# Reordering the first tile's side work and the division between two MLPs in a fused attention + MLP kernel

### What is the reference?

```python
kv_pool = kv.reshape(B, H // r, r, W // r, r, C).mean(axis=(2, 4))   # r = 4
k = v = kv_pool.reshape(B, -1, C) @ w_sr
s = (1.0 / np.sqrt(C)) * (q @ k.transpose(0, 2, 1))
a = np.exp(s - s.max(-1, keepdims=True))
a /= a.sum(-1, keepdims=True) + 1e-09
x = a @ v
h = x @ w_in
x = (np.maximum(h, 0.0) + alpha * np.minimum(h, 0.0)) @ w_out
h = x @ w_in2
return (h * (1.0 / (1.0 + np.exp(-1.702 * h)))) @ w_out2
```

### Which lines change?

Three things are altered.

1. Ahead of tile 0: on TensorE the last keys and values are made before the first tile's fifth scores, whose sixth follow at once; the fourth and fifth scores of tile 1 come later, the fifth behind the transposes of the maxima. ScalarE spreads its casts of the up weights among its other steps, and the last one goes behind the exponentials.
2. In tile 0: the low parts of the first down weights are made by GpSimd and not by VectorE, between its other weight splits. VectorE's three steps for tile 1's maxima go from before hidden chunk 3 to behind chunks 3, 4 and 6, and the inverse sums from behind chunk 5 to behind chunk 7.
3. In every tile: `divide` writes the product of PSUM and the inverse sums, rounded, straight to `y_hi`; a second multiplication writes the unrounded product back to its PSUM bank, from which `y_lo` is subtracted. TensorE does the hi passes of two chunks before it needs the lo part.

```diff
-    FIRST_SUMS_AT = 5
+    FIRST_SUMS_AT = 7
-    DOWN_LO_AT = {1: 1, 3: 2, 4: 3}
+    FIRST_MAX_AT = (3, 4, 6)
@@ GpSimd
+            def first_down_lo(i):
+                pool.wait_ge(down0_hi_made, i + 1)
+                nc.gpsimd.tensor_tensor(down_lo[0][:, piece(i)], w_raw[1][:, piece(i)], f32(down_hi[0][:, piece(i)]),
+                                        ALU.subtract).then_inc(down0_lo_made, 1)
             for i in range(PIECES):
                 first_down_alpha(i)
                 first_down_weighed(i)
-                if i >= 1:
+                if 1 <= i < PIECES - 1:
                     first_up_lo(i)
+            first_down_lo(0)
+            first_up_lo(PIECES - 1)
+            first_down_lo(1)
             second_up_lo(0)
+            first_down_lo(2)
             second_up_lo(1)
+            first_down_lo(3)
             subtract_max(0)
@@ ScalarE
             keys_values_hi(KC - 1)
+            first_up_hi(0)
             scores_to_sbuf(0, 3)
-            first_up_hi(0)
+            first_up_hi(1)
             scores_to_sbuf(0, 4)
-            for i in range(1, PIECES):
-                first_up_hi(i)
+            first_up_hi(2)
             max_to_sbuf()
...
             first_down_hi(0)
+            first_up_hi(3)
             attended_hi(0)
@@ VectorE
             def divide(t):
                 dve.wait_ge(y_complete, t * 2 + 1)
                 dve.wait_ge(inv_in, t * DMA + DMA)
-                nc.vector.tensor_tensor(y_full[:], ps_y1[:], inv_sb[:], ALU.mult).then_inc(y_made, 1)
+                nc.vector.tensor_tensor(y_hi[:], ps_y1[:], inv_sb[:], ALU.mult).then_inc(y_hi_made, 1)
+                dve.wait_ge(y_hi_made, t + 1)
+                nc.vector.tensor_tensor(ps_y1[:], ps_y1[:], inv_sb[:], ALU.mult).then_inc(y_made, 1)
                 dve.wait_ge(y_made, t + 1)
-                nc.vector.tensor_copy(y_hi[:], y_full[:]).then_inc(y_hi_made, 1)
-                dve.wait_ge(y_hi_made, t + 1)
-                nc.vector.tensor_tensor(y_lo[:], y_full[:], f32(y_hi[:]), ALU.subtract).then_inc(y_split, 1)
+                nc.vector.tensor_tensor(y_lo[:], ps_y1[:], f32(y_hi[:]), ALU.subtract).then_inc(y_split, 1)
...
-                    if first(t) and f in DOWN_LO_AT:
-                        first_down_lo(DOWN_LO_AT[f])
+                    if first(t) and f in FIRST_MAX_AT:
+                        token_max(0, FIRST_MAX_AT.index(f))
...
             first_sums_turned()
-            first_down_lo(0)
-            relu_lo(0, 0)
-            chunk_max(0, 3)
-            chunk_max(0, 4)
-            relu_lo(0, 1)
-            chunk_max(0, 5)
-            token_max(0, 0)
-            first_down_lo(DOWN_LO_AT[1])
-            relu_lo(0, 2)
-            token_max(0, 1)
-            token_max(0, 2)
+            for f in range(LAG):
+                relu_lo(0, f)
+                chunk_max(0, 3 + f)
             tile(0, True, True)
@@ TensorE
+            def first_ups(t, m):
+                up_hi_passes(t, m, 0)
+                up_hi_passes(t, m, 1)
+                up_lo_pass(t, m, 0)
+                up_lo_pass(t, m, 1)
...
-                for f in range(CH):
-                    if score and f == 1:
+                first_ups(t, 1)
+                for f in range(2, CH):
+                    if score and f == 2:
                         pe.wait_ge(q_split, t + 3)
                     up(t, 1, f)
...
             scores(0, 2)
+            keys_values(KC - 1)
             first_scores(4)
-            keys_values(KC - 1)
+            first_scores(KC - 1)
             scores(0, 3)
-            first_scores(KC - 1)
-            scores(0, 4)
...
             step.then_inc(max0_turned, 1)
+            scores(0, 4)
             pe.wait_ge(col_max_done, 1)
...
-            for f in range(LAG):
-                up(0, 0, f)
+            first_ups(0, 0)
+            up(0, 0, 2)
```

More of the change, by code:

```diff
@@ L119, in attention_mlp_kernel @@
         exp_sum = sb("exp_sum", [P, TOK])
-        y_full = sb("y_full", [P, TOK])
+        q0_raw = sb("q0_raw", [P, TOK])
         a_hi = sb("a_hi", [P, A_RING, TOK], F32R)
@@ L158, in attention_mlp_kernel @@
         kv_slots += [kv_raw[:, i].rearrange("p k w -> p (k w)") for i in range(KV_RING)]
-        q0_raw, q0_hi, q0_lo = y_full, y_hi, y_lo
+        q0_hi, q0_lo = y_hi, y_lo
         running_max0, max_row0 = exp_sum, max_sb
@@ L728, in weights_lo @@
                                         ALU.subtract).then_inc(a_split, 1)
[L730 to L733, removed]
             def relu_lo(t, f):
@@ L911, in attend, with up_hi_passes @@
                 pass_lo(ps_x[:], v_hi[:, c, :], a_lo[:, c % A_RING, :], c == KC - 1).then_inc(attended, 1)
-            def up(t, m, f):
-                src_hi, src_lo = ((x_hi, x_lo), (y_hi, y_lo))[m]
+            def up_hi_passes(t, m, f):
+                src_hi = (x_hi, y_hi)[m]
                 if first(t) and f % (CH // PIECES) == 0:
@@ L919, in up, with up_lo_pass @@
                 passes_hi(ps_h[:, f % RING, :], up_hi[m][:, cols(f)], up_lo[m][:, cols(f)], src_hi[:], True)
+            def up_lo_pass(t, m, f):
+                src_lo = (x_lo, y_lo)[m]
                 if f == 0:
@@ L922, in up @@
                 pass_lo(ps_h[:, f % RING, :], up_hi[m][:, cols(f)], src_lo[:], True).then_inc(up_done, 1)
+            def up(t, m, f):
+                up_hi_passes(t, m, f)
+                up_lo_pass(t, m, f)
+            def first_ups(t, m):
[3 more added lines that the diff above has]
+                up_lo_pass(t, m, 1)
             def down(t, m, f):
```

### What does the profiler show before the change?

The page is one execution under the profiler, slowest core; times in us unless marked ns, Lnnn a source line. Parts: engine busy times, 40 slices in busy tenths (PEclk is TensorE's granted clock), DMA queues, the critical chain, the costliest instruction groups (busy, mean ns, idle before and its releaser), DMA issues.

```text
span 1298.8 us, 19668 instructions
## 1 busy us (share of the span) xinstructions
PE 1284.1 (99%) x5657; PEld 1054.1 (81%) x5657; DVE 984.5 (76%) x1740; ACT 909.0 (70%) x1574; POOL 412.6 (32%) x319
## 2 busy tenths in 40 slices
PE   7999999999999999999999999999999999999998
PEld 5778888888888888888888888888888888888886
DVE  6897877867778778687787786877867868778765
ACT  5767777777667776777777767777777667776765
POOL 4645224053151340522504315224053151340400
PEclk9999999999999999999999999999999999999999
DMA  9000000001000000000000100001001000000000
GB/s 380 20 17 25 25 8 32 16 16 32 8 24 24 8 32 8 24 24 16 24 24 8 32 8 24 24 8 32 16 16 32 8 24 24 8 24 8 17 17 9
DMA packets 17935, 36.81 MB, mean 28 GB/s; under 512 B 3456, under 2 KB 3584, under 8 KB 17280
## 3 DMA queue, kind: packets, MB, share of 16 engines
q1 hardware_dynamic: 17632, 36.54, 8.5%
q10 hardware_dynamic: 288, 0.07, 0.0%
HBM read 30.22 MB, written 6.39 MB: 28 GB/s over the span
## 4 chain that ended last, share of the span: by engine, by line
PE 97%; DVE 2%; DMA 1%; SPq 0%; ACT 0%; issue 0%; DVEq 0%
PE ps_y L848 14%; PE ps_y L844 14%; PE ps_y L845 14%; PE ps_h L848 13%; PE ps_h L844 13%; PE ps_h L845 13%; PE ps_x L848 2%; PE ps_s L844 2%; PE ps_x L844 2%; PE ps_x L845 2%; PE ps_s L848 2%; PE ps_s L845 2%; DMA down_full<-kvT 1%; PE ps_y L903 0%; SPq L310 0%; DVE running_max L651 0%
## 5 line engine op out<-in xcount | busy, mean ns | idle before, releaser
L737 DVE SCALAR_TENSOR_TENSOR g_lo<-ps_h,g_hi 128x512 fp32r<-128x512 f32 x384 | 262.6, 689 | 189.0 <-ACT g_hi L528 183.7
L380 POOL TENSOR_TENSOR s_sb<-s_sb,max_sb 128x512 f32<-128x512 f32 x138 | 178.4, 1328 | 685.4 <-DMA max_sb<-max_row 685.4
L532 ACT ACTIVATE g_full<-ps_h 128x512 f32<-128x512 f32 x384 | 229.8, 599 | 189.5 <-PE ps_h L848 178.8
L528 ACT ACTIVATE g_hi<-ps_h 128x512 fp32r<-128x512 f32 x384 | 226.3, 596 | 152.3 <-PE ps_h L848 151.8
L848 PE MATMUL ps_y<-g_lo,down_hi 128*128 128x512 f32 x768 | 299.1, 389 | 2.2 <-DVE g_lo L737 2.2
L844 PE MATMUL ps_y<-g_hi,down_hi 128*128 128x512 f32 x768 | 299.0, 389 | 0.0
L845 PE MATMUL ps_y<-g_hi,down_lo 128*128 128x512 f32 x768 | 298.7, 389 | 0.0
L747 DVE TENSOR_TENSOR g_lo<-g_full,g_hi 128x512 fp32r<-128x512 f32 x384 | 264.8, 695 | 42.3 <-ACT g_hi L536 35.7
L848 PEld LDWEIGHTS ps_y<-g_lo,down_hi 128*128 128x128 f32 x768 | 144.2, 188 | 33.2 <-DVE g_lo L737 3.1
L845 PEld LDWEIGHTS ps_y<-g_hi,down_lo 128*128 128x128 f32 x768 | 144.2, 188 | 30.0
L392 POOL TENSOR_TENSOR exp_sum<-exp_sum,s_sb 128x512 f32<-128x512 f32 x92 | 140.1, 1523 | 89.4 <-ACT s_sb L509 88.8
(11 more groups left out here) (172 smaller groups left out, 1717.5 us busy)
## 6 DMA issues: line engine op xcount, KB each, us to landing
inv_sb<-inv_row SPq DMA_DIRECT2D x24, 256.0 KB, 3.1
outT<-out_sb SPq DMA_DIRECT2D x24, 256.0 KB, 2.0
q_raw<-qT SPq DMA_DIRECT2D x23, 256.0 KB, 2.7
max_sb<-max_row SPq DMA_DIRECT2D x23, 256.0 KB, 3.1
w_raw<-kvT SPq DMA_DIRECT2D x4, 512.0 KB, 5.4
kv_raw<-kvT SPq DMA_DIRECT2D x4, 512.0 KB, 11.7
g_full<-kvT SPq DMA_DIRECT2D x2, 512.0 KB, 7.7
down_full<-kvT SPq DMA_DIRECT2D x2, 512.0 KB, 9.4
```

The lines of the kernel that those rows point to most:

```text
L380: nc.gpsimd.tensor_tensor(s_sb[:, c, :], s_sb[:, c, :], max_sb[:], ALU.subtract).then_inc(diff_done, 1)
L528: nc.scalar.activation(g_hi[:, f % RING, :], ps_h[:, f % RING, :], ACT.Relu).then_inc(act_done, 1)
L532: nc.scalar.activation(g_full[:, f % RING, :], ps_h[:, f % RING, :], ACT.Gelu_apprx_sigmoid).then_inc(act_done, 1)
L737: nc.vector.scalar_tensor_tensor(g_lo[:, f % RING, :], ps_h[:, f % RING, :], 0.0, f32(g_hi[:, f % RING, :]), ALU.max, ALU.subtract).then_i ...
```

### How long did it take before?

| what | value |
|---|---|
| median of 3 runs | 1300.91 us |
| the profiled execution, its own time | 1300.55 us |
| its span in the profile | 1298.8 us |
| TensorE busy | 1284.1 us (99%) |
| VectorE busy | 984.5 us (76%) |
| ScalarE busy | 909.0 us (70%) |
| GpSimd busy | 412.6 us (32%) |
| granted TensorE clock | 9 in all 40 slices (9 is 90% or more) |

### What happened to the run time?

Run time stayed within half a per cent, up by 0.24%.

The changed kernel took 1303.89 us (median of 10 runs, 1303.08 to 1305.55), against 1300.70 us for the kernel before (10 runs, 1300.63 to 1301.08). The ratio is 1.0024, with a 95% interval of 1.0016 to 1.0033: slower by 3.2 us. The profiled execution took 1303.97 us, with a span of 1302.2 us against 1298.8 us.

The account below looks back on a forecast made before the run. TensorE was taken to bound the kernel, busy 1284.1 of 1298.8 us. Savings of 1.0 + 2.2 + 1.15 + 0.2 less 1.2 gave about 3.4 us, hence 1297.5 us, between 1296.0 and 1299.5.

Parts of the forecast that it names:

- Keys and first maxima sooner: Ahead of tile 0: last keys start about 0.8 us sooner and the maxima begin about 1.0 us earlier, saving 1.0 us.
- Waits for g_lo gone in tile 0: In tile 0: VectorE loses four down splits, so g_lo comes in time for the down products, saving 2.2 us.
- The wait at tile 1's first attention product: At tile 1's first attention product: maxima finish later relative to TensorE, giving a new wait of 1.2 us.
- Division in tile 0: In tile 0's division: waits of 0.9 and about 0.25 us go, saving 1.15 us.
- Last tile: In the last tile: y_hi comes about 0.45 us sooner, y_lo about 0.27 later, saving about 0.2 us.
- The loop: In the looped tiles: the later first lo pass delays the first gelu by 0.46 us, which its slack should hold.
- The rival that the prediction named: In 22 loop tiles: delay not held, 0.2 us lost each, 4.4 in all, about 1302.0 us; slower by over 0.2%: 0.02.

### Why was the prediction wrong?

The prediction was 1297.5 us, faster by 3.4 us; the kernel took 1303.89 us, slower by 3.2 us. **The main cause is the late maxima of tile 1, made later still by a slow store on their way.** TensorE stood 2.1 us for a_hi and 1.0 us for a_lo at the first attention product of tile 1, where it had not stood before, and products behind it began 3.65 us later against the kernel before; in the profiled execution it then ran at a lower clock, for 1.62 us more. The kernel before with the moves in tile 0 alone (maxima later, low parts of the down weights on GpSimd) took 1304.74 us (ratio 1.0029). The changed kernel with the maxima alone put back in their place, GpSimd's added work kept, took 1301.26 us (ratio 1.0005): those waits were gone, and waits of 2.3 us for the leaky-ReLU g_lo were back.

Point by point, with the gain or loss read as the shift of TensorE's products between one trace of each kernel:

- **Keys and first maxima sooner: 1.0 us forecast, 0.62 measured.** The mechanism held. The size is uncertain: in four kernels that are alike up to this product it began at 31.32 to 31.77 us, so the missing 0.38 us is no more than this spread.
- **Waits for g_lo gone in tile 0: 2.2 us forecast, 1.80 measured.** Three small waits stayed, one of 0.29 us. VectorE's last three running maxima of tile 1 took 1.79, 1.17 and 1.18 us while GpSimd worked on the weights; the mean of that operation over the run is 0.70 us. The Trainium skill says (SBUF — State Buffer, Who interferes with whom) that a VectorE instruction with two SBUF inputs contends with a GpSimd instruction that reads SBUF; these rows agree.
- **The wait at tile 1's first attention product: 1.2 us forecast, 3.65 measured. This is the step that failed, by its size.** The prediction took the maxima to be 1 to 2.4 us later, against a slack of 3.1 us and a TensorE that is 2.2 us nearer. TensorE was 2.4 us nearer, and VectorE had the maxima 2.2 us later (store issued at 50.94 us, before at 48.72), both close to the forecast. What it left out was that a step behind the maxima could take longer than before: the store of 2 KB landed in 3.2 us instead of 1.3, so that the subtraction began 4.2 us later (57.38 and 53.18 us). The packets show what the store met: a 16384-byte instruction packet from 51.65 to 53.07 us; the store's last packet started at 53.08. Before, that packet came at 54.18 us, 4.5 us behind the store's last. The change brought them together from both sides: the packet 2.5 us sooner, as TensorE's products, and the store 2.2 us later. When 24 waits were added to TensorE's stream, the overlap shrank, the store took 1.07 us less to land and the waits fell by 1.1 us. Taking the 1.85 us that the store took longer (3.18 less 1.33) off the 3.65 leaves an estimate of 1.8 us; no run had these late maxima and a quick store.
- **The clock: left out of the prediction, 1.62 us in the profiled execution.** Behind the wait, matmuls started 0.43 us apart instead of 0.23 for some 3.5 us, and the granted clock read 0.75 and 0.91. It does not fall alike in each execution: the ten runs of the changed kernel go from 1303.08 us at a mean clock of 1.000 to 1305.55 us at 0.996. So even the run that reads 1.000 is 2.4 us slower than the kernel before.
- **Division in tile 0: 1.15 us forecast, 1.67 measured, and then given back.** TensorE no longer waited for y_hi and y_lo. But the next thing that it needs from VectorE, the first g_lo of the second MLP, did not come sooner by as much: the cast ahead of it took 1.20 us instead of 0.43, beside GpSimd's sums, and the two chunks of hi passes brought the first lo pass 0.46 us later. TensorE waited 0.88 and 0.46 us for g_lo and lost 1.93 us in all. The prediction had slack hold the later lo pass in the loop, and put nothing against the gain in tile 0. With the new division and its order of passes alone, the kernel before took 1300.69 us, against 1300.73 without them, measured alongside: no gain. This was the second step that failed.
- **Last tile: 0.2 us forecast, 0.08 measured.** y_hi cost 0.78 us of waiting instead of 1.24, and y_lo came later.
- **The loop: no loss forecast, 0.39 us measured over 22 tiles.** The rival that the prediction named, a loss of 0.2 us in each looped tile, did not come. A loss of that kind, of 0.15 us a tile, did show in the kernel before with the new division and the old order of passes, where y_lo came just too late for its pass: a tile of 52.59 us instead of 52.44, and 1304.11 us.

The Trainium skill says (DMA: Bandwidth & Descriptors, Queues, rings and completion order) that a DMA engine turns between its queues packet by packet and drains a whole one first, and that a semaphore increment lands only after all earlier writes from that engine. The traces agree as to the order: the store's last packet started 0.01 to 0.08 us after the instruction packet's end in the four traces with an overlap. It also says (Runtime: NRT & Kernel Launch, Instruction fetch mechanics) that crossing a 16 KiB boundary costs one bump of the DMA tail, "mostly hidden". The traces show a cost in another place: the store of the maxima behind such a packet landed up to 2.0 us later.

### What carries over to other kernels?

When a wait of the bounding engine is removed, it reaches every later rendezvous sooner; work postponed to make room for it arrives later. Both differences come off the same slack, so the slack must be measured to the operation that reads the result, with the DMA steps on the way, and a small DMA on such a path deserves a margin for what else is on its queues. Freeing one operation of VectorE from contention with GpSimd can leave the next one in it: look at what VectorE does next while GpSimd is still busy. One drop of TensorE's clock cost 1.6 us in the profiled execution, half of the gain that was forecast, so the stretch behind each new wait belongs in the range.

### What did the runs show of the hardware that was not expected?

- A 2 KB store to HBM landed in 1.33 to 1.38 us in the 180 cases of eight traces in which no instruction packet met it, and in 3.1 to 3.3 us in three, in which a 16384-byte instruction packet (1.29 to 1.42 us long) overlapped it; with a shorter overlap it took 2.1 us.
- The clock can fall after a short gap, and need not. The same waits of 2.1 and 1.0 us at the same product were followed by a granted clock of 0.75 in the changed kernel and by 1.00 in the one with the shortened maxima.
- A multiplication that reads and writes one PSUM bank took 0.70 us, and a subtraction with one PSUM and one SBUF operand 0.69 us, also beside a busy GpSimd; a cast between SBUF tensors took 1.20 to 1.52 us beside GpSimd in some places instead of 0.42, but 0.43 us in others, beside the same sums (at 75.56 us in the kernel before). What decides between the two is open.
